# Ordering the end of a weight fold and the second tile's transform at the start of a layer

**Profiler page.** The page is one execution under the profiler, slowest core; times in us unless marked ns, Lnnn a source line. Parts: engine busy times, 40 slices in busy tenths (PEclk is TensorE's granted clock), DMA queues, the critical chain, the costliest instruction groups (busy, mean ns, idle before and its releaser), DMA issues.

```text
span 1016.7 us, 11653 instructions
## 1 busy us (share of the span) xinstructions
PE 999.1 (98%) x4610; PEld 832.2 (82%) x4610; DVE 632.0 (62%) x640; ACT 655.6 (64%) x733; POOL 89.2 (9%) x95
## 2 busy tenths in 40 slices
PE   7979999999999999999999999999999999999997
PEld 6868888888888888878888888888888888888886
DVE  3357887887887887899645445445545545544443
ACT  2247887887787787778766566565555655565554
POOL 3370000000000005860000000000000000000000
PEclk9979999999999999999999999999999999999999
DMA  9420010010010010230020020010002002000101
GB/s 241 132 83 1 1 42 1 1 41 1 1 42 1 1 42 32 63 135 0 1 78 1 1 83 1 1 51 33 0 1 83 1 1 78 1 1 0 42 1 42
DMA packets 8482, 34.59 MB, mean 34 GB/s; under 512 B 1338, under 2 KB 2042, under 8 KB 6508
## 3 DMA queue, kind: packets, MB, share of 16 engines
q1 hardware_dynamic: 5612, 25.03, 7.4%
q0 software_dynamic: 2816, 8.82, 2.9%
HBM read 21.34 MB, written 12.48 MB: 33 GB/s over the span
## 4 chain that ended last, share of the span: by engine, by line
PE 59%; DVE 1%; ACT 0%; issue 0%; DVEq 0%; ACTq 0%
PE ACC L397 11%; PE ACC L402 10%; PE ACC L398 10%; PE PQ L382 8%; PE PQ L381 8%; PE PQ L380 8%; DVE Gl L625 1%; PE PQ L353 0%; PE PQ L354 0%; PE PQ L359 0%; PE PQ L355 0%; PE PQ L358 0%; PE PQ L360 0%; PE PQ L357 0%; DVE H L607 0%; DVE Gl L627 0%
## 5 line engine op out<-in xcount | busy, mean ns | idle before, releaser
L397 PE MATMUL ACC<-Gh,W 128*128 128x512 f32 (+1 forms) x768 | 298.7, 389 | 3.8 <-DVE Gl L625 2.8
L398 PE MATMUL ACC<-Gl,W 128*128 128x512 f32 (+1 forms) x768 | 297.0, 387 | 0.0
L627 DVE TENSOR_TENSOR Gl<-G,Gh 128x1024 fp32r<-128x1024 f32 (+1 forms) x96 | 115.5, 1203 | 214.6 <-ACT Gh L483 214.6
L402 PE MATMUL ACC<-Gh,W 128*128 128x512 f32 (+1 forms) x768 | 234.7, 387 | 0.0
L542 ACT ACTIVATE H<-PQ 128x1024 f32<-128x1024 f32 (+1 forms) x96 | 97.1, 1011 | 131.0 <-PE PQ L382 131.0
L397 PEld LDWEIGHTS ACC<-Gh,W 128*128 128x128 f32 x768 | 144.7, 188 | 38.1 <-issue 4.4
L398 PEld LDWEIGHTS ACC<-Gl,W 128*128 128x128 f32 x768 | 144.8, 188 | 28.0
L402 PEld LDWEIGHTS ACC<-Gh,W 128*128 128x128 f32 x768 | 144.0, 188 | 25.4
L483 ACT ACTIVATE Gh<-G 128x1024 fp32r<-128x1024 f32 (+1 forms) x96 | 100.1, 1042 | 75.2 <-PE ACC L402 71.5
L382 PE MATMUL PQ<-y_hl,W3l 128*128 128x512 f32 (+1 forms) x384 | 147.9, 385 | 0.0
L381 PE MATMUL PQ<-y_hl,W3h 128*128 128x512 f32 (+1 forms) x384 | 147.9, 385 | 0.0
(11 more groups left out here) (70 smaller groups left out, 922.5 us busy)
## 6 DMA issues: line engine op xcount, KB each, us to landing
xr<-in_x SPq DMA_DIRECT2D x16, 384.0 KB, 4.2
raw<-in_w POOLq DMA_DIRECT2D x24, 256.0 KB, 3.1
y_scratch<-y_st SPq DMA_DIRECT2D x5, 1024.0 KB, 3.9
y_in<-y_scratch SPq DMA_DIRECT2D x5, 1024.0 KB, 8.2
out_y<-y_st SPq DMA_DIRECT2D x5, 1024.0 KB, 5.8
wn<-in_wa POOLq DMA_DIRECT2D x4, 256.0 KB, 11.0
wn<-in_wb POOLq DMA_DIRECT2D x4, 256.0 KB, 11.7
out_y<-y_st SPq DMA_DIRECT2D x2, 512.0 KB, 3.3
```

Source lines behind the costliest of these rows:

```text
L397: mm(o, W[:, 0, sl], Gh[:, j, c:c + w], start=f == 0, stop=False)
L398: mm(o, W[:, 0, sl], Gl[:, j, c:c + w], start=False, stop=False)
L402: ins = mm(o, W[:, 1, sl], Gh[:, j, c:c + w], start=False, stop=f == NF - 1)
L627: tt(Gl[:, j, 0:n], G[:, j, 0:n], f32(Gh[:, j, 0:n]), ALU.subtract).then_inc(lo_ready, 1)
```

**Timings so far.**

- time, median of three: 1018.0 us
- profiled execution: its own time, its span: 1018.47 us, 1016.7 us
- TensorE matmul busy: 999.1 us (98%)
- VectorE busy: 632.0 us (62%)
- ScalarE busy: 655.6 us (64%)
- GpSimd busy: 89.2 us (9%)
- share of TensorE in the chain that ended last: 59%
- share of VectorE in that chain: 1%

**Task.**

```python
def _attn_ref(x):                      # x: (2, 3008, 256), float32
    X = np.fft.fft(x, axis=1)
    X = np.fft.fft(X, axis=2)
    return X.real.astype(np.float32)

def _moe_ref(x, w_in, w_out):          # w_in (256, 2048), w_out (2048, 256)
    h = x @ w_in
    g = np.where(h > 0.0, h, np.exp(np.minimum(h, 0.0)) - 1.0)
    return (g @ w_out).astype(np.float32)

def _moe2_ref(x, w_in, w_out, alpha):  # alpha (2048,)
    h = x @ w_in
    g = np.maximum(h, 0.0) + alpha * np.minimum(h, 0.0)
    return (g @ w_out).astype(np.float32)

# reference: _moe2_ref(_moe_ref(_attn_ref(x) as 6016 rows of 256))
```

**Modification.** Folds 6 and 7 of `W1` (slices 12 to 15) leave the first stage and follow `flip2(0)` on TensorE, and their splits follow `eo_hi(0)` and `eo_lo(0)`. GpSimd moves row 0 in two parts: slices 0 to 11 at first, and slices 12 to 15 after the first piece of `W2`; `up1` of slice 12 waits for the second. `flip2(1)` moves from before slice 8 to before slice 3, ahead of the first `down1`, and writes PSUM bank 1; there `eo_hi(1)` stands ahead of `g_hi` and `eo_lo(1)` ahead of `g_lo` and `elu`. The other tiles keep slice 8 and bank 0.

```diff
--- before.py
+++ after.py
@@ -32,7 +32,9 @@
 SPLIT_AT = (9, 10, 11, 12)
 U_AT = 10
 U_PARTS = ((B * (K2 - 1), 0), (B, N1))
-FLIP_AT = 8
+FLIP_AT = (3, 8, 8, 8, 8)
+LATE_F = 12
+FOLDS, LATE_FOLDS = 8, 2
 
 
 def program(nc, x, wa, wb, w2, w3, w4, alpha, c47, cw, cf, out):
@@ -134,6 +136,10 @@
         def y_free(n):
             return 16 * n + (16 if n >= NT else 0)
 
+
+        def flip_bank(t):
+            return FLIP_AT[t - 1] % 2 if t else 0
+
         def eo(t, k, parts=1):
             o = t % 2 * EOW + k * TW
             return EO[:, o:o + parts * TW]
@@ -250,17 +256,21 @@
             load(1)
 
 
-            gp.wait_ge(w1l_ready, 8)
-            for p, part in ((0, 2), (32, 3), (64, 2)):
-                gp.dma_start(f32(W1e[p:p + 1, :]).rearrange("p (f c) -> p f c", f=NF), f32(W1[0:1, :, part, :])).then_inc(w1e_in, 16)
-            gp.wait_ge(w1e_in, 48)
-            gp.memset(f32(W1[0:1, :, 2:4, :]), 0.0).then_inc(w1_ready, 1)
+            def move_row(n, a, b):
+                for p, part in ((0, 2), (32, 3), (64, 2)):
+                    row = f32(W1e[p:p + 1, :]).rearrange("p (f c) -> p f c", f=NF)[:, a:b, :]
+                    gp.dma_start(row, f32(W1[0:1, a:b, part, :])).then_inc(w1e_in, 16)
+                gp.wait_ge(w1e_in, 48 * (n + 1))
+                gp.memset(f32(W1[0:1, a:b, 2:4, :]), 0.0).then_inc(w1_ready, 1)
+
+            gp.wait_ge(w1l_ready, FOLDS - LATE_FOLDS)
+            move_row(0, 0, LATE_F)
 
             for k, (_, hi, lo) in enumerate(pieces):
                 if k == after_w2:
                     gp.wait_ge(f2_done, NT)
                 if k > after_w2:
-                    gp.wait_ge(down_done, NF * (LAST - 1) + FLIP_AT - 2 + W34_PACE * (k - after_w2))
+                    gp.wait_ge(down_done, NF * (LAST - 1) + FLIP_AT[LAST - 1] - 2 + W34_PACE * (k - after_w2))
                 gp.wait_ge(raw_in[k % 2], 16 * (k // 2 + 1))
                 chain(gp.tensor_scalar(hi, raw[:, k % 2, :], 1.0, 0.0, ALU.mult, ALU.add))
                 ins = gp.tensor_tensor(lo, raw[:, k % 2, :], f32(hi), ALU.subtract)
@@ -269,6 +279,9 @@
                 gp.wait_ge(ready, k + 1 if k < after_w2 else k + 1 - after_w2)
                 if k + 2 < len(pieces):
                     load(k + 2)
+                if k == 0:
+                    gp.wait_ge(w1l_ready, FOLDS)
+                    move_row(1, LATE_F, NF)
 
         @block.tensor
         def _(pe):
@@ -316,7 +329,7 @@
             flip1(1)
             pe.wait_ge(cw_in, 16)
             for c in range(2, NX):
-                if c - 2 < 8:
+                if c - 2 < FOLDS - LATE_FOLDS:
                     fold_w1(c - 2)
                 if c == U_AT:
                     row128()
@@ -328,16 +341,18 @@
                     pe.wait_ge(t1a_ready, NX)
                     pe.wait_ge(t1b_ready, NX)
                 else:
-                    pe.wait_ge(comb_ready, NF * (t - 1) + FLIP_AT - 1)
+                    pe.wait_ge(comb_ready, NF * (t - 1) + FLIP_AT[t - 1] - 1)
                 for q in range(NQ):
                     k2, b = TILE_K2[t * K2T + q // B], q % B
-                    o = PQ[:, 0, q * PT:(q + 1) * PT]
+                    o = PQ[:, flip_bank(t), q * PT:(q + 1) * PT]
                     parts = [(COLS.index((k2, b, cs)), cs) for cs in range(2 if k2 else 1)]
                     for n, (c, cs) in enumerate(parts):
                         ins = mm(o, T1[:, c, :], m64[cs], start=n == 0, stop=n == len(parts) - 1)
                 ins.then_inc(f2_done, 1)
 
             flip2(0)
+            for i in range(FOLDS - LATE_FOLDS, FOLDS):
+                fold_w1(i)
 
             def up1(t, f):
                 s = NF * t + f
@@ -347,7 +362,9 @@
                     pe.wait_ge(e_in[t % 2], 48 * (t // 2 + 1))
                 if s >= 2:
                     pe.wait_ge(comb_ready, s - 1)
-                if t < LAST and f == FLIP_AT:
+                if s == LATE_F:
+                    pe.wait_ge(w1_ready, 2)
+                if t < LAST and f == FLIP_AT[t]:
                     pe.wait_ge(eol_ready, t + 2)
                 o = PQ[:, j, TW:2 * TW]
                 mm(o, W1[:, f, 2, :], eo(t, 1), start=True, stop=False)
@@ -417,7 +434,7 @@
                 up1(0, f)
             for s in range(3, S1):
                 t, f = s // NF, s % NF
-                if f == FLIP_AT and t < LAST:
+                if t < LAST and f == FLIP_AT[t]:
                     flip2(t + 1)
                     down1(s - 3)
                     up1(t, f)
@@ -464,7 +481,7 @@
             def eo_hi(t):
                 act.wait_ge(f2_done, t + 1)
                 fn(eo(t, 0, 2).rearrange("p (e q k) -> p e q k", e=2, k=N1),
-                   PQ[:, 0, :].rearrange("p (q e k) -> p e q k", e=2, k=N1), ACT.Copy).then_inc(eoh_ready, 1)
+                   PQ[:, flip_bank(t), :].rearrange("p (q e k) -> p e q k", e=2, k=N1), ACT.Copy).then_inc(eoh_ready, 1)
 
             def copy_q(s):
                 act.wait_ge(q_done, s + 1)
@@ -507,20 +524,25 @@
                 fn(y_hl[:, k * TW:(k + 1) * TW], y_in[:, k * TW:(k + 1) * TW], ACT.Copy).then_inc(y0h_ready, 1)
 
             eo_hi(0)
+            for i in range(FOLDS - LATE_FOLDS, FOLDS):
+                w1_hi(i)
             copy_q(0)
             for s in range(S1):
                 t, f = s // NF, s % NF
-                flip_next = f == FLIP_AT - 1 and t < LAST
+                flip_next = t < LAST and f == FLIP_AT[t] - 1
                 if f == 2 and t:
                     y_plus(t - 1)
                 if not flip_next and s + 1 < S1:
                     copy_q(s + 1)
                 neg(s)
+                if flip_next and t == 0:
+                    eo_hi(t + 1)
                 if s:
                     g_hi(s - 1, -1.0)
                 exp_neg(s)
+                if flip_next and t:
+                    eo_hi(t + 1)
                 if flip_next:
-                    eo_hi(t + 1)
                     copy_q(s + 1)
                 if t == LAST and f in SPLIT_AT:
                     y0_split_hi(SPLIT_AT.index(f))
@@ -592,10 +614,12 @@
             def eo_lo(t):
                 dve.wait_ge(eoh_ready, t + 1)
                 tt(eo(t, 2, 2).rearrange("p (e q k) -> p e q k", e=2, k=N1),
-                   PQ[:, 0, :].rearrange("p (q e k) -> p e q k", e=2, k=N1),
+                   PQ[:, flip_bank(t), :].rearrange("p (q e k) -> p e q k", e=2, k=N1),
                    f32(eo(t, 0, 2)).rearrange("p (e q k) -> p e q k", e=2, k=N1), ALU.subtract).then_inc(eol_ready, 1)
 
             eo_lo(0)
+            for i in range(FOLDS - LATE_FOLDS, FOLDS):
+                w1_lo(i)
 
             def combine(s):
                 j, m = s % 2, width(s) - TW
@@ -642,7 +666,7 @@
 
             for s in range(S1):
                 t, f = s // NF, s % NF
-                after_flip = f == FLIP_AT and t < LAST
+                after_flip = t < LAST and f == FLIP_AT[t]
                 combine(s)
                 if s >= 2 and not after_flip:
                     g_lo(s - 2, -1.0)
@@ -650,10 +674,13 @@
                     y_minus(t - 1)
                 if s and not after_flip:
                     elu(s - 1)
-                if f == FLIP_AT - 1 and t < LAST:
+                if t < LAST and f == FLIP_AT[t] - 1:
+                    if t == 0:
+                        eo_lo(t + 1)
                     g_lo(s - 1, -1.0)
                     elu(s)
-                    eo_lo(t + 1)
+                    if t:
+                        eo_lo(t + 1)
                 if t == LAST and f - 1 in SPLIT_AT:
                     y0_split_lo(SPLIT_AT.index(f - 1))
```

**Effect.** New time over old: 0.9937, so faster.

The changed kernel takes 1010.77 us (median of five, 1010.61 to 1011.54), the kernel before 1017.68 us beside it (1015.24 to 1018.95). The ratio is 0.9937, with a 95% interval from 0.9922 to 0.9951: 5 to 8 us less. In a second series it took 1011.67 us against 1016.95 us, ratio 0.9950 (0.9934 to 0.9967). The profiled execution took 1011.54 us for a span of 1009.7 us, where the one of before had 1018.47 us and 1016.7 us. In the second series one execution of the changed kernel, at 2599 us, was disturbed; its median is little moved by it.

What follows compares the result with a forecast made beforehand. TensorE, 98% busy, was taken to bound the kernel. Idle time and half clock at two gaps, 9.7 us, less 1.6 us of remaining waits, gave 8.1 us gained: 1010.2 us, range 1008.4 to 1013.0 us.

Steps and rivals of the forecast that it cites:

- The first gap: Between flip2(0) and the first up1: 2.42 us idle while EO is split; two folds, 3.4 us, more than fill it.
- The second gap: Before the first down1: 2.81 us idle; flip2(1), some 3.5 us, moves in, yet some 1.2 us of waiting stays.
- 0.4 us more at slice 3: up1 of slice 3 waits perhaps 0.4 us more for EO of tile 1, whose split follows the same chain.
- The clock: Behind both gaps: half clock costs about 1.6 and 2.9 us; one chance in three that 2 to 3 us are lost again.
- The size of the sum: Start of the first layer: 9.7 us of idle time and half clock, less 1.6 us, gives 8.1 us gained.
- the half clock behind the second gap: After the wait before the first down1: 5.9 us at 0.50 of the clock, costing about 2.9 us.
- GpSimd's later pieces: GpSimd's W2 pieces come later but should hold nobody up: two slices of TensorE last longer than a piece.
- The way to the other side: Around slice 3: splitting tile 1's EO first starves down1 and up1, half clock over 10 us, 1019 us; slower 0.02.

**Why the prediction was right.**

**Main cause.** TensorE, which is busy 98% of the time and sets the time, stood still twice at the start of the first layer, for 2.42 us and 2.81 us, and in the profiled execution ran at half clock behind both gaps, 3.4 us at 0.52 and 5.9 us at 0.50 of its speed. The change puts work that had to be done anyway into both gaps, two weight folds into the first and the second tile's transform into the second: no idle time is left in the first, 1.07 us in the second, and the clock stays at 1.00. The up of slice 9 starts 6.9 us earlier (93.44 us, not 100.34 us), and nothing more comes or goes after it (the spans of the two profiled executions differ by 7.0 us): the medians went from 1017.68 us to 1010.77 us, where 1010.2 us was forecast.

**The first gap.** Two folds of 1.72 us were to cover 2.42 us. They do: the EO split for which TensorE had waited now ends while the second fold runs. With the late folds alone the kernel gained 3.5 us (1013.39 us against 1016.87 us).

**The second gap.** The chain of VectorE and ScalarE from the first up to the first Gl was put at 9.6 us at full clock, with 1.2 us of waiting left, and 0.4 us more at slice 3. Measured: 1.07 and 0.36 us. The chain took 10.0 us (56.09 to 66.05 us), of which some 0.4 us is the first up starting while the last fold still ran. Some luck is in this: against the profile of before, the elu was 0.45 us longer and Gl 0.36 us shorter, and neither was foreseen. With the early transform alone the kernel gained 2.8 us (1014.12 us).

**The clock.** It was forecast that closing the gaps would keep the clock up, with one chance in three that the remaining wait would still bring it down. It didn't: the mean clock was 0.999 or 1.000 in all 14 executions of the changed kernel. That the clock is a cause of its own is shown by the kernel before with matmuls that nobody reads in both gaps, which moves no work and took 1014.66 us against 1016.95 us: 2.3 us, although its first elu was 1.1 us longer, when the changed kernel gained 5.3 us beside it. The remaining 3 us are about what the idle time itself gives by the profiles, 3.4 us. The 51 executions of the kernel before say the same: the five with a mean clock of 1.000 had a median of 1013.76 us, and the 13 with 0.994 or 0.995 one of 1018.24 us, 4.5 us apart with nothing changed.

**The size of the sum.** The sum was 5.2 us of idle time and 4.5 us of half clock, less 1.6 us of waiting that would stay: 8.1 us. 6.9 us came, and 5.3 us in a second series. The terms by the profiles: 5.23 us of idle time became 1.86 us (1.07 + 0.36 + 0.43), 3.4 us gained; 1.6 and 2.9 us of clock came back whole; together 7.9 us. Off that go 0.66 us in the first stage, where the first fold started at 12.27 us and not at 11.61 us for want of its weights, an accident (the wait was 0.96 us in this execution and 0.28 us in another). Some 0.3 us stay unexplained. Between these two profiles the terms of the sum are therefore right within 0.3 us each. For a typical execution one is mis-sized: the half clock behind the second gap. The sum took 2.9 us from one profile; in another execution of the kernel before TensorE waited 2.93 us there and then ran at full clock, with a span of 1014.8 us and not 1016.7 us. The sum thus described an execution of the kernel before that lost nearly the most (mean clock 0.994, 1018.47 us against a median of 1017.68 us), and the typical gain is smaller. That 1010.2 us met 1010.77 us within 0.6 us is in part luck: the 8.1 us were taken from a median of three (1018.0 us) that lay 1.05 us above that of the second series, and there the changed kernel took 1011.67 us.

**What it did not see.** A wait of 0.43 us before the down of slice 2. It is GpSimd's doing: the change holds up its splitting of W2 until the late row is moved, so that it lasts until 88.5 us, where in the kernel before it was over at 72.1 us. Beside it VectorE's elu took 1.62 to 1.68 us and the Gl ahead of this wait 1.90 us; with GpSimd's work moved ahead both took 1.22 us, this wait was gone and the one before the first down fell to 0.63 us. That GpSimd's later pieces would hold nobody up was right of the data, and not of VectorE.

**The way to the other side.** Splitting the second tile's EO ahead of the slices' own work on VectorE and ScalarE was feared to starve TensorE. The opposite holds: with that split in its old place the kernel took 1015.07 us and not 1011.67 us, since the up of slice 3 then waited 3.58 us for it.

**What to carry to other kernels.**

Count a gap on the bounding engine twice, once as idle time and once as slow matmuls behind it, and look for work that has to be done anyway and depends on nothing that the gap waits for. Ask how long the chain is that ends the gap: once work fills the time, the chain's own operations set what remains, and one order of two splits was worth 3.4 us here. Before taking a clock loss from a profile into a sum, look at a second profile, or at the granted clock of every execution, and at what the helper engines are made to do at the new place.

**What the runs showed of the hardware.**

- Whether TensorE's clock falls behind a gap isn't told by the gap's length alone. It fell behind 2.42 us in all three profiles that have that gap (the kernel before twice, and with the early transform alone), behind 2.81 us (the kernel before) and 2.99 us (with the late folds alone), and not behind 2.93 us (the kernel before, second profile) nor 3.58 us (the changed kernel with the second tile's EO split late). It fell behind no wait of 1.92 us or less. At the very start the profiles give 1.00 behind a first wait of about 5 us, but there 16 matmuls took 3.46 us and the next 16 took 2.05 us (the kernel before, second profile); whether that is the clock isn't shown. The two levels were always 1.00 and 0.50, 2.4 and 1.2 GHz, with values between only where a window held both. The Trainium skill, "TensorE: Matmul & The Clock Gate", section "What's actually happening", has two levels too, and says of a kernel's start that how many matmuls run slow there differs between runs of one kernel. Here the same is seen later in a kernel: slow for 3.4 and 5.9 us in one execution, only behind the first gap in the next.
- VectorE's elu and Gl, whose two inputs lie in SBUF, took 1.22 us alone and up to 2.32 us beside GpSimd's splitting of weights. Where they overlap either side can be the longer one: GpSimd's tensor_tensor took up to 2.16 us and not 1.27 us, and in the changed kernel a Gl kept its 1.22 us while GpSimd's tensor_scalar beside it took 0.93 us and not 0.63 us. The EO split on VectorE, of the same size but with one input in PSUM, took 1.21 to 1.23 us everywhere. By the Trainium skill, "SBUF — State Buffer", section "SBUF: two separate sides", a VectorE operation with two SBUF inputs and a GpSimd operation that reads SBUF take turns at a shared port, and whichever comes first keeps it. Which operations were long agrees with that.
